# Between two expert stages: tiles turned through four PSUM banks, copies shared by two engines, softplus in two passes

**Profiler page.** The page is one execution under the profiler, slowest core; times in us unless marked ns, Lnnn a source line. Parts: engine busy times, 40 slices in busy tenths (PEclk is TensorE's granted clock), DMA queues, the critical chain, the costliest instruction groups (busy, mean ns, idle before and its releaser), DMA issues.

```text
span 719.0 us, 13666 instructions
## 1 busy us (share of the span) xinstructions
PE 650.1 (90%) x3733; PEld 532.0 (74%) x3734; DVE 351.0 (49%) x623; ACT 296.0 (41%) x443; POOL 197.2 (27%) x291
## 2 busy tenths in 40 slices
PE   2999379999999999872899999999999999999994
PEld 2888248888888888551588878888887887888883
DVE  3888675565566656118632626236244444522211
ACT  2345625464556456062522626235244444422220
POOL 2000021222122222100332434444443534433332
PEclk9999689999999999985999999999999999999998
DMA  6977768755675561452541545517236272211110
GB/s 189 377 268 244 263 203 341 260 171 203 214 240 183 189 232 46 157 184 79 175 165 59 182 153 176 185 59 245 93 96 231 91 250 75 67 62 59 44 58 19
DMA packets 40003, 118.44 MB, mean 165 GB/s; under 512 B 9533, under 2 KB 10557, under 8 KB 38413
## 3 DMA queue, kind: packets, MB, share of 16 engines
q1 hardware_dynamic: 27222, 89.51, 36.5%
q0 software_dynamic: 10608, 28.08, 11.5%
q10 hardware_dynamic: 2154, 0.60, 0.4%
HBM read 103.40 MB, written 18.43 MB: 169 GB/s over the span
## 4 chain that ended last, share of the span: by engine, by line
PE 74%; DMA 11%; DVE 5%; issue 5%; ACT 2%; POOL 2%; POOLq 0%; SPq 0%; DVEq 0%; ACTq 0%
PE bank L778 10%; PE bank L780 10%; PE bank L758 10%; PE bank L779 10%; PE bank L760 9%; PE bank L759 9%; DMA acc<-out_dram,picked_target 6%; PE bank L767 4%; PE bank L749 3%; DMA out_dram<-yrow,picked_target 2%; PE bank L652 2%; PE bank L645 2%; PE bank L632 2%; PE bank L846 1%; DVE yrow L1087 1%
## 5 line engine op out<-in xcount | busy, mean ns | idle before, releaser
L758 PE MATMUL bank<-W,xTh 128*128 (+1 forms) x360 | 148.9, 414 | 5.1 <-DVE xTl L1071 2.8
L778 PE MATMUL bank<-W,hTh 128*128 x360 | 141.0, 392 | 3.1 <-DVE yrow L1087 2.2
L760 PE MATMUL bank<-W,xTl 128*128 (+1 forms) x360 | 141.0, 392 | 0.0
L759 PE MATMUL bank<-W,xTh 128*128 (+1 forms) x360 | 140.5, 390 | 0.0
L780 PE MATMUL bank<-W,hTl 128*128 x360 | 140.4, 390 | 0.0
L779 PE MATMUL bank<-W,hTh 128*128 x360 | 140.1, 389 | 0.0
L528 ACT ACTIVATE hrow<-bank 128x512 f32<-128x512 f32 x90 | 53.7, 597 | 151.8 <-PE bank L760 151.8
L532 ACT CAST hTh<-bank 128x512 fp32r<-128x512 f32 x90 | 52.9, 587 | 147.2 <-PE bank L767 103.5
L1077 DVE TENSOR_TENSOR hTl<-bank,hTh 128x512 fp32r<-128x512 f32 x90 | 62.0, 689 | 91.7 <-ACT hTh L532 86.4
L1071 DVE TENSOR_TENSOR xTl<-bank,xTh 128x512 fp32r<-128x512 f32 x47 | 32.5, 692 | 122.6 <-ACT xTh L524 119.6
L778 PEld LDWEIGHTS bank<-W,hTh 128*128 128x128 f32 x360 | 67.6, 188 | 20.0 <-issue 6.2
(11 more groups left out here) (162 smaller groups left out, 642.7 us busy)
## 6 DMA issues: line engine op xcount, KB each, us to landing
raw<-moe_w_dram SPq DMA_DIRECT2D x64, 512.0 KB, 6.7
x_all<-moe_w_dram SPq DMA_DIRECT2D x64, 512.0 KB
qkv<-att_in_dram SPq DMA_DIRECT2D x12, 1024.0 KB, 7.7
x_d<-x_all SPq DMA_DIRECT2D x12, 256.0 KB, 8.1
out_dram<-zeros SPq DMA_DIRECT2D x1, 3072.0 KB, 13.5
x_all<-x_d SPq DMA_DIRECT2D x12, 256.0 KB, 5.4
xrow<-x_d,picked_ids POOLq DMA_INDIRECT x45, 3.6
gate_row<-gates_d,picked_gate POOLq DMA_INDIRECT x29
```

Source lines behind the costliest of these rows:

```text
L758: pe.matmul(h_ps[half][:, :], xTh[:, k, :], hi, start=(k == 0), stop=False)
L759: pe.matmul(h_ps[half][:, :], xTh[:, k, :], lo, start=False, stop=False)
L760: last = pe.matmul(h_ps[half][:, :], xTl[:, k, :], hi, start=False, stop=(k == KD - 1))
L778: pe.matmul(y_ps[:, :], hTh[:, k, :], hi, start=(k == 0), stop=False)
```

**Starting point.**

| what | before |
|---|---|
| median of three runs | 721.77 us (716.38 to 722.67) |
| span of the profiled execution | 719.0 us |
| TensorE busy | 650.1 us, 90% |
| VectorE busy | 351.0 us, 49% |
| ScalarE busy | 296.0 us, 41% |
| last weight-stage output of stage one kept, until the first x tile of stage two is split | about 299 to 347 us |
| granted clock from 306 to 313, 313 to 325, 325 to 343 us | 0.57, 0.93, 0.50 |

**Reference program.**

```python
logits = x @ w_gate                                  # 1536 x 8
noise_scale = np.log1p(np.exp(x @ w_noise))          # softplus
noisy_logits = logits + noise_scale * noise
top2 = np.argpartition(-noisy_logits, 2, axis=1)[:, :2]
top2_l = np.take_along_axis(noisy_logits, top2, axis=1)
top2_l = top2_l - top2_l.max(-1, keepdims=True)
top2_w = np.exp(top2_l)
top2_w /= top2_w.sum(-1, keepdims=True) + 1e-09
for e in range(E):
    for k in range(2):
        mask = top2[:, k] == e
        h = np.maximum(x[mask] @ w1[e], 0.0)
        out[mask] += top2_w[mask, k, None] * (h @ w2[e])
```

**Patch.** Tiles are turned through banks 6, 7, 0 and 4 in turn. ScalarE copies tiles 0, 2, 4 and 6; VectorE copies 1, 3, 5 and 7 to 11, in between its work on the logits. The softplus is taken once for the first eight tiles and once for the last four, with a load of the Exp table asked for behind each; VectorE adds the noise in the same two parts, both after the last logits are scaled.

```diff
+        x2t_ps = [banks[6], banks[7], banks[0], banks[4]]
+        KEPT_BY = [(0, 2, 4, 6), (1, 3, 5, 7, 8, 9, 10, 11)]
+        def wait_x2_kept(eng, t):
+            b = 0 if t in KEPT_BY[0] else 1
+            eng.wait_ge(x2_kept[b], KEPT_BY[b].index(t) + 1)
...
-            for t in range(TT):
+            for t in KEPT_BY[0]:
                 keep_x2(t)
-                if t % 4 == 3 and t > 3:
-                    soften(t // 4 - 1)
-            soften(TT // 4 - 1)
+            soften(0, 2)
+            nc.scalar.preload_act_table(ACT.Exp)
+            soften(2, 3)
+            nc.scalar.preload_act_table(ACT.Exp)
             act.wait_ge(gate_in, 2)
...
             def turn_x2(t):
 
                 pe.wait_ge(got[t], 16)
-                if t >= 2:
-                    pe.wait_ge(x2_kept, t - 1)
+                if t >= 4:
+                    wait_x2_kept(pe, t - 4)
...
             def score_gates(i):
 
-                pe.wait_ge(x2_kept, 4 * i + 4)
+                for t in range(4 * i, 4 * i + 4):
+                    wait_x2_kept(pe, t)
...
+            def keep_x2(t):
+
+                dve.wait_ge(x2_turned, t + 1)
+                if t >= 8:
+                    dve.wait_ge(lg2_done, t // 4 - 1)
+                nc.vector.tensor_copy(x2T[:, t % 8, :, :], split4(x2t_ps[t % 4][:, :])).then_inc(x2_kept[1], 1)
...
-            for i in range(TT // 4):
-                keep_logits2(i)
-                scale_logits(i)
-                if i > 0:
-                    add_noise(i - 1)
-                    best_at(range(4 * i - 4, 4 * i))
-            add_noise(TT // 4 - 1)
+            keep_x2(1)
+            keep_x2(3)
+            keep_logits2(0)
+            keep_x2(5)
+            scale_logits(0)
+            keep_x2(7)
+            keep_x2(8)
+            keep_logits2(1)
+            keep_x2(9)
+            scale_logits(1)
+            keep_x2(10)
+            keep_x2(11)
+            keep_logits2(2)
+            scale_logits(2)
+            add_noise(0, 2)
+            best_at(range(0, 8))
+            add_noise(2, 3)
```

More of the change, by code:

```diff
@@ L205, in moe_pipeline @@
         got = [sem(f"got{t}") for t in range(TT)]
-        x2_turned, x2_kept, lg2_done, lg2_kept, lg2_turned = (
-            sem(n) for n in ("x2_turned", "x2_kept", "lg2_done", "lg2_kept", "lg2_turned"))
+        x2_turned, lg2_done, lg2_kept, lg2_turned = (
+            sem(n) for n in ("x2_turned", "lg2_done", "lg2_kept", "lg2_turned"))
+        x2_kept = [sem(f"x2_kept{b}") for b in range(2)]
         z_ready, soft_done = sem("z_ready"), sem("soft_done")
@@ L250, in moe_pipeline @@
         rank_ps, count_ps, inv_ps = banks[6], banks[7], banks[5]
+        x2t_ps = [banks[6], banks[7], banks[0], banks[4]]
+        KEPT_BY = [(0, 2, 4, 6), (1, 3, 5, 7, 8, 9, 10, 11)]
+        assert TT == 12
+        def wait_x2_kept(eng, t):
+            b = 0 if t in KEPT_BY[0] else 1
+            eng.wait_ge(x2_kept[b], KEPT_BY[b].index(t) + 1)
         Wf = W[:, :, :, :].rearrange("p a b n -> p (a b n)")
@@ L593, in _ @@
             stage(0)
+            soft_steps = [0]
             def keep_x2(t):
@@ L599, in keep_x2, with soften @@
                     act.wait_ge(lg2_done, t // 4 - 1)
[L600 to L606, removed]
+                nc.scalar.copy(x2T[:, t % 8, :, :], split4(x2t_ps[t % 4][:, :])).then_inc(x2_kept[0], 1)
+            def soften(lo, hi):
+                before = soft_steps[0]
+                part = soft[:, 4 * lo:4 * hi, :]
+                act.wait_ge(z_ready, hi)
+                for n, (f, src, scale, bias) in enumerate(((ACT.Abs, shifted[:, 4 * lo:4 * hi, :], 1.0, 0.0),
                                                            (ACT.Exp, part, -1.0, 0.0), (ACT.Ln, part, 1.0, 1.0))):
                     if n > 0:
-                        act.wait_ge(soft_done, 3 * i + n)
+                        act.wait_ge(soft_done, before + n)
                     nc.scalar.activation(part, src, f, scale=scale, bias=bias).then_inc(soft_done, 1)
-            for t in range(TT):
+                soft_steps[0] += 3
+            for t in KEPT_BY[0]:
                 keep_x2(t)
-                if t % 4 == 3 and t > 3:
-                    soften(t // 4 - 1)
-            soften(TT // 4 - 1)
+            soften(0, 2)
+            nc.scalar.preload_act_table(ACT.Exp)
+            soften(2, 3)
+            nc.scalar.preload_act_table(ACT.Exp)
             act.wait_ge(gate_in, 2)
@@ L822, in turn_x2 @@
                 pe.wait_ge(got[t], 16)
-                if t >= 2:
-                    pe.wait_ge(x2_kept, t - 1)
+                if t >= 4:
+                    wait_x2_kept(pe, t - 4)
                 for k in range(KD):
-                    last = pe.transpose(banks[6 + t % 2][:, k * P:(k + 1) * P], x_all[:, t, k * P:(k + 1) * P], ident[:, :])
+                    last = pe.transpose(x2t_ps[t % 4][:, k * P:(k + 1) * P], x_all[:, t, k * P:(k + 1) * P], ident[:, :])
                 last.then_inc(x2_turned, 1)
             def score_gates(i):
-                pe.wait_ge(x2_kept, 4 * i + 4)
+                for t in range(4 * i, 4 * i + 4):
+                    wait_x2_kept(pe, t)
                 for k in range(KD):
@@ L1148, in scale_logits, with add_noise @@
                 nc.vector.tensor_tensor(out=logits[:, part, :], in0=both[:, :, 0:E], in1=gate, op=ALU.mult)
[L1150 to L1154, removed]
+            def add_noise(lo, hi):
+                part = slice(4 * lo, 4 * hi)
+                dve.wait_ge(soft_done, 3 if lo == 0 else 6)
+                dve.wait_ge(z_ready, hi)
                 step(nc.vector.scalar_tensor_tensor(out=soft[:, part, :], in0=shifted[:, part, :], scalar=0.0,
@@ L1158, in add_noise @@
                 step(nc.vector.tensor_tensor(out=logits[:, part, :], in0=logits[:, part, :], in1=soft[:, part, :], op=ALU.add))
-                best(range(4 * i, 4 * i + 4))
-            for i in range(TT // 4):
-                keep_logits2(i)
-                scale_logits(i)
-                if i > 0:
-                    add_noise(i - 1)
-                    best_at(range(4 * i - 4, 4 * i))
-            add_noise(TT // 4 - 1)
+                best(range(4 * lo, 4 * hi))
+            keep_x2(1)
[15 more added lines that the diff above has]
+            add_noise(2, 3)
             nc.vector.tensor_tensor(out=denom[:, 0, :], in0=mx[:, :, 1], in1=mx[:, :, 0],
```

**Outcome.** The edit hardly moved the run time (-0.35%).

| what | before | changed |
|---|---|---|
| median of 20 runs each | 721.87 us (716.38 to 725.71) | 719.88 us (714.68 to 722.43) |
| ratio changed to before | | 0.9965, 95% interval [0.995, 0.998] |
| span of the profiled execution | 719.0 us | 712.5 us |

The medians lie 2.0 us apart; by the ratio the change makes the kernel faster by about 2.5 us (0.0035 of 721.87; by the interval 1.4 to 3.6 us). A later series gave less: ratio 0.9983 [0.9961, 1.0004], about 1.2 us.

The account below looks back on a forecast made before the run. One serial chain across the engines between the expert stages was taken to bound the kernel; the last noise would come at about 324.6 instead of 326.58, so 721.8 - 2.0 = 719.8 us, 8 times in 10 between 716.0 and 722.5.

Parts of the forecast that it names:

- a serial chain: Between the two expert stages: reload, turn, copy, score, softplus, route run serially across engines; whatever is lost there, the kernel loses.
- Turning and copying worth 0.2 us: Tiles 8 to 11 before the last scoring: it starts about 0.2 us before its 320.13, tiles 10 and 11 turned earlier.
- VectorE's copies of tiles 8 to 11 in a row: Before the last scoring: VectorE copies these one after another at 0.69 us each against 0.59, with the logits between.
- The softplus behind the last logits worth 1.8 us: After the last scaled logits: fewer table loads in the last pass; called the larger part of the 2.0 us saved.
- the turning itself: Turning of tiles between the stages: little to win, since extra banks help only once TensorE waits, 0.68 us at 318.34.
- VectorE and not ScalarE comes last: Before the last noise: ScalarE ends at 324.0, VectorE's noise and best of eight tiles at about 324.6.
- the requested Exp table: Behind the first eight tiles' softplus: Exp preloaded while scoring runs, so the last pass costs Abs, Exp, one load, Ln.
- The clock as the way to slower: TensorE stays at its lower clock through the last seven tiles: 5 us more, about 725; slower by over 1%: 0.02.

**Why the prediction was right.**

The prediction was 719.8 us and the median 719.88; the kernel before was at 721.87 in the same series. By the ratio (0.9965) the change takes about 2.5 us off, 1.4 to 3.6 us by the interval; a second series of the changed kernel gave 0.9983 [0.9961, 1.0004]. That the median came within 0.1 us of the forecast is luck: single executions of the kernel before spread from 716.38 to 725.71 us, and two terms of the sum were off, one up and one down.

The main cause is the table loads of ScalarE (each 1.28 us) behind the last logits. Before, ScalarE was a whole softplus behind when the last logits were scaled, and the last noise waited 4.51 us for Ln, load, Exp, load, Ln; now it waits 2.87 us. With the two banks and ScalarE's copies left alone and the Ln replaced so that no table is loaded between the stages, this wait fell from 4.52 to 1.96 us, and the kernel took 716.26 us against 722.11, ratio 0.9924 [0.9897, 0.9951]. So the loads did hold up the kernel before. Only 3.1 of these 5.5 us are found in the trace, so it is the waits in the traces, and not this time, that say how much of the change's own gain is theirs.

Times in the points below are from single traces. The four banks with the copies shared with VectorE are called the turning half, the regrouped softplus with the two requests for Exp the softplus half.

Point by point:

- **That a serial chain sets the time between the stages: right.** From the last noise to the fetch of the second stage's first tile took 14.26 us in both traces of the kernel before and 14.27 us in both of the changed kernel. What the noise gains is handed on whole to that fetch.
- **Turning and copying worth 0.2 us: too small.** At the same, high clock the way from the first scoring to the last took 8.02 us before and 7.49 us now, 0.5 us. I had looked only at the last four tiles and the one late copy of tile 8; from the second scoring to the third, where that copy stands, it is 0.35 us (4.28 us before, 3.93 us now). The other 0.2 us lies between the first two scorings (3.74 and 3.56 us), and I had left it out. The bank count itself brought no gain that the traces show (there are two more banks, not four as I wrote): with the softplus half alone and two banks kept, first to last scoring fell by 0.6 us (9.34 to 8.73 us, both at the low clock), nearly all between the second scoring and the third (4.29 to 3.74 us). The load in front of tile 8's copy was what cost the time, and VectorE's copies of tiles 8 to 11 in a row give 0.2 us of it back in the full change (3.93 instead of 3.74 us), as the prediction feared.
- **The softplus behind the last logits worth 1.8 us: right, 1.6 us measured** (4.51 less 2.87). Together with 0.5 us for the scorings and 0.1 us less from the last scoring to its scaled logits that is 2.25 us, where the sum said 2.0.
- **That the turning itself holds little to win: wrong.** Either half of the change shortens the wait of the last noise by itself. The turning half takes it from 4.51 to 3.62 us, with the softplus still in three passes: ScalarE has fewer tiles to copy and is not behind any more when the last logits come. The softplus half takes it to 3.53 us, both together to 2.87. From the first scoring to the last noise, each compared at equal clock, the turning half gained 1.1 us, the softplus half 1.7 and both 2.25. The prediction put all but 0.2 us on the softplus, which as a split is wrong; its total comes out all the same, since both halves shorten the same wait.
- **That VectorE and not ScalarE comes last in the new order: right.** ScalarE's last pass ends at 321.74 us, VectorE's search for the best experts of the first eight tiles at 322.33, and the noise starts at 322.36. With the Ln gone from the changed kernel and ScalarE done 1.9 us before the noise, the noise did not move: 2.88 us behind the scaled logits. The load that is left is hidden by 0.6 us.
- **That the requested Exp table is loaded off the path while scoring runs: right, but only where ScalarE has time for it.** Without the two requests the last noise waited 3.63 us, 0.76 more. With all copies left on ScalarE the requested load began at 320.97 us, after the scaling of the last logits had started at 320.86, and the noise waited 3.53 us.
- **The clock as the way to slower (5 us more): it is real, but costs about 2 us, and both kernels meet it.** The kernel before ran the stretch from 308 to 311 us once at a granted clock of 0.50 (1.2 GHz) and once at 1.00 (2.4 GHz), and the changed kernel once at 1.00 and once at 0.52. TensorE had stood idle for the loads of the tiles just before, 1.8 to 1.9 us and then 1.0 to 1.4 us in these four. The longer second waits stood before the low clock (1.20 and 1.40 us, against 0.98 and 1.00), but they do not decide it: the turning half ran at 1.00 after 1.29 us, the kernel before without Ln at 0.50 after 1.01 us. From the first turned tile to the last noise the low clock cost 2.0 us in the kernel before, 1.7 in the changed one and 2.4 in the changed one without Ln. In the kernel before it had ended after tile 5, where I had feared it for the last seven tiles. Whether the change also makes it rarer is open: three of four traces with two banks ran this stretch at 0.50, three of six with four banks at 0.50 to 0.63. The Trainium skill, "TensorE: Matmul & The Clock Gate", Part 1, says that the clock gate's activity window runs free of the kernel, so that one kernel shows different numbers of slow matmuls from run to run; the traces agree in that the same program ran this stretch at either clock.

That is also how the two profiled executions came to lie 6.5 us apart. The changed one ended stage one 0.4 us later. The stretch from the keeping of stage one's last tile up to the last noise gives 4.6 us (28.19 less 23.60), of which 2.1 us also lie between the two traces of the kernel before, at the low and at the high clock; some 0.5 us more comes behind it, where the first tile of stage two is turned 3.7 us after its fetch instead of 4.2. About 1.8 us is the second stage, and the chain of waits of the kernel before has there, between 399.79 and 420.19 us, three transfers of 7.52, 5.26 and 4.64 us that the changed kernel's chain does not have (two more such groups follow, from 535 and from 573 us on):

```profile
399.79 7.52 DMA acc<-out_dram,picked_target
409.00 5.26 DMA out_dram<-yrow,picked_target
415.55 4.64 DMA acc<-out_dram,picked_target
```

These are rows of the kernel before, chain of waits from 345 us on; nothing in the change touches them. They come and go: the second traces of both kernels have one such group each, from 571 and from 569 us on. The first stage ended between 297.06 and 301.00 us in ten traces of kernels that are all alike up to there. That much differs from one execution to the next, and it is larger than the effect.

Left open: the two kernels without Ln gained more in their times than their traces explain. For the kernel before without Ln it is 5.5 us (3.5 to 7.4) against 3.1 in the trace. The changed kernel without Ln was timed at a ratio of 0.9923 (six runs) and then at 0.9948, with the changed kernel itself beside it at 0.9983, although the last noise waits equally long in both (2.87 us). Whether table loads cost something besides the time that they take on the chain, whether the approximated softplus changed the routing, or whether few runs made this, was not settled. The times of the parts (the turning half alone 0.9977 [0.9949, 1.0005], the softplus half alone 0.9973 [0.9941, 1.0005], the full change without the requests for Exp 0.9982 [0.9959, 1.0005]) tell none of them from the kernel before, nor from the full change. What is said of the parts rests on single traces. The wait of the last noise repeated within 0.01 us where a kernel was traced twice (4.52 and 4.51, 2.87 and 2.87, 2.88 and 2.87); the scoring stretches depend on the clock, and at the high one they agree as well: first to last scoring took 7.49, 7.50 and 7.51 us in the changed kernel, in the turning half alone and in the changed kernel without Ln.

**What to carry to other kernels.**

Before regrouping work, list what the late engine still owes when the last input arrives, with the table loads between: here that list (Ln, load, Exp, load, Ln) was worth 1.6 us of the 2.25 us seen in the traces. It can be shortened from two sides, by fewer table switches (the regrouped softplus) and by taking other work off the late engine (the copies); here each side alone did more than half of it, and the extra banks showed no gain. A table load asked for early was free here only where ScalarE was idle by then, and once it is hidden the next engine in line, here VectorE with its 2.9 us for eight tiles, is the limit. For effects of a few tenths of a per cent, measure distances between marks inside the trace and compare stretches at the same granted clock; whole spans of single executions differed by more than the effect.

**What the runs showed of the hardware.**

- Every table load took 1.28 us, and nothing else stood around it: in the second trace of the kernel before, a load at 324.08 us began 0.02 us after the activation of 323.83 ended, and the next activation began at 325.37, 0.01 us after the load. The Trainium skill, "ScalarE: Activation LUTs", What ACT_TABLE_LOAD costs, gives about 1.28 us for the load, which these traces confirm, and about 1.38 us more for a drain with every switch, which they do not show: these two activations on either side of a load start 1.54 us apart.
- Replacing Ln by Relu took away every load between the stages, so Exp, Abs, Relu and the copies ran under one table here, and Ln under another. Copies and Abs needed no load behind Ln either: in the first trace of the kernel before, Ln starts at 317.49, a copy at 317.63 and Abs at 319.98 us, and the next load, for Exp, stands at 320.23.
- The granted clock differed between executions of the same program in a stretch with the same work and nearly the same idle time ahead of it (0.50 and 1.00 from 308 to 311 us; idle 1.94 and then 1.20 us, 1.81 and then 0.98 us), and it was worth 2.0 us.
